# The second product in single steps of three steps ago, with its two halves staggered

**Profile.** The page is one execution under the profiler, slowest core; times in us unless marked ns, Lnnn a source line. Parts: engine busy times, 40 slices in busy tenths (PEclk is TensorE's granted clock), DMA queues, the critical chain, the costliest instruction groups (busy, mean ns, idle before and its releaser), DMA issues.

```text
span 2273.7 us, 60952 instructions
## 1 busy us (share of the span) xinstructions
PE 2257.8 (99%) x25632; PEld 2032.8 (89%) x25632; DVE 1686.8 (74%) x1796; ACT 1221.9 (54%) x1456; POOL 28.8 (1%) x29
## 2 busy tenths in 40 slices
PE   7999999999999999999999999999999999999999
PEld 6898989999999999999999998989898989898988
DVE  7877777777777777777777777777777777777755
ACT  4555555555555555555555555555555555555544
POOL 5000000000000000000000000000000000000000
PEclk9999999999999999999999999999999999999999
DMA  6201011010111111110101101011111111010010
GB/s 155 46 18 33 16 32 32 18 30 16 32 32 26 22 24 25 32 32 16 32 16 32 32 16 32 16 32 32 23 25 20 28 32 31 17 32 17 22 25 15
DMA packets 310847, 66.56 MB, mean 29 GB/s; under 512 B 271904, under 2 KB 308768, under 8 KB 310816
## 3 DMA queue, kind: packets, MB, share of 16 engines
q1 hardware_dynamic: 310816, 66.10, 13.9%
HBM read 40.89 MB, written 25.17 MB: 29 GB/s over the span
## 4 chain that ended last, share of the span: by engine, by line
PE 98%; DVE 1%; SPq 0%; DMA 0%; issue 0%; ACT 0%
PE py L492 34%; PE ph L387 26%; PE ph L400 21%; PE py L496 15%; PE py L494 1%; PE py L498 1%; PE ph L389 0%; PE ph L402 0%; DMA x_squares<-in_x 0%; SPq L229 0%; PE py L414 0%; DVE g L750 0%; DVE a_rest L771 0%; DVE g_lo L759 0%; SPq L236 0%
## 5 line engine op out<-in xcount | busy, mean ns | idle before, releaser
L494 PE MATMUL py<-wout,g_hi 64*128 64x384 f32 x4096 | 1178.9, 354 | 0.0
L492 PE MATMUL py<-wout,g_hi 64*128 64x384 f32 x4096 | 1178.6, 354 | 0.0
L498 PE MATMUL py<-wout,g_lo 64*128 64x192 f32 x4096 | 1010.4, 247 | 0.0
L496 PE MATMUL py<-wout,g_lo 64*128 64x192 f32 x4096 | 1010.3, 247 | 0.0
L574 ACT ACTIVATE act<-ph 128x1024 f32<-128x1024 f32 x512 | 521.0, 1018 | 680.9 <-PE ph L402 673.5
L496 PEld LDWEIGHTS py<-wout,g_lo 64*128 64x128 f32 x4096 | 768.0, 187 | 12.1
L498 PEld LDWEIGHTS py<-wout,g_lo 64*128 64x128 f32 x4096 | 768.0, 188 | 0.0
L492 PEld LDWEIGHTS py<-wout,g_hi 64*128 64x128 f32 x4096 | 753.2, 184 | 12.2 <-DVE g_lo L759 0.3
L494 PEld LDWEIGHTS py<-wout,g_hi 64*128 64x128 f32 x4096 | 753.2, 184 | 0.0
L759 DVE TENSOR_TENSOR g_lo<-g,g_hi 128x1024 fp32r<-128x1024 f32 x512 | 624.8, 1220 | 126.2 <-ACT g_hi L568 122.9
L752 DVE SCALAR_TENSOR_TENSOR g<-ph,act 128x1024 f32<-128x1024 f32 x256 | 312.6, 1221 | 216.9 <-ACT act L574 216.9
(11 more groups left out here) (104 smaller groups left out, 3423.2 us busy)
## 6 DMA issues: line engine op xcount, KB each, us to landing
x_squares<-in_x SPq DMA_DIRECT2D x256, 64.0 KB, 2.2
raw_in<-mid_dram SPq DMA_DIRECT2D x248, 64.0 KB, 2.3
mid_dram<-mid SPq DMA_DIRECT2D x32, 384.0 KB, 2.6
out_y<-raw_out SPq DMA_DIRECT2D x31, 384.0 KB, 2.7
raw_out<-in_moe_w_out SPq DMA_DIRECT2D x8, 384.0 KB, 4.7
raw_in<-in_moe_w_in SPq DMA_DIRECT2D x8, 256.0 KB, 3.3
raw_in<-in_moe_w_in SPq DMA_DIRECT2D x16, 128.0 KB, 3.7
conv<-mid_dram SPq DMA_DIRECT2D x8, 64.0 KB, 2.4
```

Source lines behind the costliest of these rows:

```text
L492: nc.tensor.matmul(py[:, c_0, 0:2 * channels], g_hi[low, s, toks_0], w[low, f, :], start=start, stop=False)
L494: nc.tensor.matmul(py[:, c_1, 0:2 * channels], g_hi[high, s, toks_1], w[high, f, :], start=start, stop=False)
L496: mm_0 = nc.tensor.matmul(py[:, c_0, 0:channels], g_lo[low, s, toks_0], w[low, f, 0:channels], start=False, stop=stop)
L498: mm_1 = nc.tensor.matmul(py[:, c_1, 0:channels], g_lo[high, s, toks_1], w[high, f, 0:channels], start=False, stop=stop)
```

**Old kernel.**

- median of 3 runs: 2275.23 us (2274.69 to 2275.41)
- the profiled execution's own time: 2275.49 us
- its span: 2273.7 us
- TensorE matmul busy: 2257.8 us, 99%
- VectorE busy: 1686.8 us, 74%
- ScalarE busy: 1221.9 us, 54%
- mean granted TensorE clock: 0.998

**Computes.**

```python
out = np.einsum('hk,bskhg->bshg', w, x_unf)      # w: softmax of weight, x_unf: 7 shifted views of x
x = out.reshape(B * S, D)                        # 16384 x 192
h = x @ w_in;  x = (h - np.tanh(h)) @ w_out      # first layer
h = np.maximum(x @ w_in2, 0.0)
return h * h @ w_out2                            # second layer
```

**Modification.**

`LAG` is 3. In each step TensorE takes part a, then the second product of the step three before, then part b. The second product covers one step (two blocks of hidden channels) for each pair of token groups, and within a block the high half takes g_lo first and g_hi second while the low half takes g_hi first and g_lo second. Counts of semaphores follow, and some work of ScalarE and VectorE moves by one step.

```diff
@@ -52,7 +52,7 @@
 DMA = 16
 SQUARE = 32
 G_BUFS = 4
-LAG = 2
+LAG = 3
 
 
 def conv_ffn_ffn(nc, x, weight, w_in_1, w_out_1, w_in_2, w_out_2, out):
@@ -464,10 +464,10 @@
 
 
                 if first_use:
-                    q = quarters - 1 if layer and j == 4 else j // q_steps
+                    q = quarters - 1 if layer and j >= 4 else j // q_steps
                     pe.wait_ge(weights_ready[layer], W_PARTS * (q + 1))
                 pe.wait_ge(g_lo_ready, n + 1)
-                w, parts = wout[layer], 3 * n
+                w, parts = wout[layer], 6 * n
                 for i, (c_0, c_1) in enumerate(((0, 1), (2, 3), (1, 0), (3, 2))):
                     opens = j == 0 and i < 2
                     if isinstance(n, int) and n == 0 and i == 0:
@@ -482,47 +482,50 @@
                         pe.wait_ge(g_used, 2 * n)
                     else:
                         pe.wait_ge(out_part, parts + (0, 0, 2, 4)[i])
-                    for f in range(PER_STEP * j, PER_STEP * (j + 2)):
-                        if i == 0 and f == PER_STEP * (j + 1):
-                            pe.wait_ge(g_lo_ready, n + 2)
+                    for f in range(PER_STEP * j, PER_STEP * (j + 1)):
                         s, at = f // PER_STEP % G_BUFS, f % PER_STEP * TILE
                         toks_0 = slice(at + c_0 * P, at + (c_0 + 1) * P)
                         toks_1 = slice(at + c_1 * P, at + (c_1 + 1) * P)
                         start, stop = opens and f == 0, i >= 2 and f == blocks - 1
+                        if start:
+                            nc.tensor.matmul(py[:, c_1, 0:2 * channels], g_hi[high, s, toks_1], w[high, f, :],
+                                             start=True, stop=False)
+                        else:
+                            nc.tensor.matmul(py[:, c_1, 0:channels], g_lo[high, s, toks_1], w[high, f, 0:channels],
+                                             start=False, stop=False)
                         nc.tensor.matmul(py[:, c_0, 0:2 * channels], g_hi[low, s, toks_0], w[low, f, :],
                                          start=start, stop=False)
-                        nc.tensor.matmul(py[:, c_1, 0:2 * channels], g_hi[high, s, toks_1], w[high, f, :],
-                                         start=start, stop=False)
+                        if start:
+                            mm_1 = nc.tensor.matmul(py[:, c_1, 0:channels], g_lo[high, s, toks_1],
+                                                    w[high, f, 0:channels], start=False, stop=False)
+                        else:
+                            mm_1 = nc.tensor.matmul(py[:, c_1, 0:2 * channels], g_hi[high, s, toks_1], w[high, f, :],
+                                                    start=False, stop=stop)
                         mm_0 = nc.tensor.matmul(py[:, c_0, 0:channels], g_lo[low, s, toks_0], w[low, f, 0:channels],
                                                 start=False, stop=stop)
-                        mm_1 = nc.tensor.matmul(py[:, c_1, 0:channels], g_lo[high, s, toks_1],
-                                                w[high, f, 0:channels], start=False, stop=stop)
                     if i < 3:
+                        mm_1.then_inc(out_part, 1)
                         mm_0.then_inc(out_part, 1)
-                        mm_1.then_inc(out_part, 1)
-                mm_0.then_inc(g_used, 2)
-                mm_1.then_inc(g_used, 2)
+                mm_1.then_inc(g_used, 1)
+                mm_0.then_inc(g_used, 1)
 
             def round_of(t, base):
 
 
                 peeled = isinstance(t, int)
-                for two in range(0, 2 * steps, 2):
-                    layer = two // steps
-                    for k in (two, two + 1):
-                        split, tile = ((in_split, t), (mid_split, t - 1))[layer] if k % steps == 0 else (None, None)
-                        into_hidden_a(layer, k % steps, base + k, split, tile, first_use=peeled and t == layer)
-                    for k in (two, two + 1):
-                        into_hidden_b(layer, k % steps, base + k)
-                    n = base + two - LAG
-                    if two < LAG:
+                for k in range(2 * steps):
+                    layer, n = k // steps, base + k - LAG
+                    split, tile = ((in_split, t), (mid_split, t - 1))[layer] if k % steps == 0 else (None, None)
+                    into_hidden_a(layer, k % steps, base + k, split, tile, first_use=peeled and t == layer)
+                    if k < LAG:
                         first = peeled and t == 1
-                        out_of_hidden(0 if first else 1, steps - LAG + two, n, first_use=first)
-                    elif two < steps + LAG:
-                        out_of_hidden(0, two - LAG, n, before=2 * t - 1 if two == LAG else None)
+                        out_of_hidden(0 if first else 1, steps - LAG + k, n, first_use=first)
+                    elif k < steps + LAG:
+                        out_of_hidden(0, k - LAG, n, before=2 * t - 1 if k == LAG else None)
                     else:
-                        out_of_hidden(1, two - LAG - steps, n, before=end_1(t) if two == LAG + steps else None,
+                        out_of_hidden(1, k - LAG - steps, n, before=end_1(t) if k == LAG + steps else None,
                                       first_use=peeled and t == 1)
+                    into_hidden_b(layer, k % steps, base + k)
 
 
             pe.wait_ge(head_of_ready, 5)
@@ -537,29 +540,27 @@
             conv_rest(0)
             first_of_hidden()
             conv_rest(1)
-            for two in range(2, steps, 2):
-                for k in (two, two + 1):
-                    into_hidden_a(0, k, k, first_use=True)
-                for k in (two, two + 1):
-                    into_hidden_b(0, k, k)
-                out_of_hidden(0, two - LAG, two - LAG, first_use=True)
+            for k in range(2, steps):
+                into_hidden_a(0, k, k, first_use=True)
+                if k >= LAG:
+                    out_of_hidden(0, k - LAG, k - LAG, first_use=True)
+                into_hidden_b(0, k, k)
             round_of(1, step_1(1))
             with pe.Fori(2, last) as t:
                 round_of(t, step_1(t))
             round_of(last, step_1(last))
 
-            for two in range(0, steps + LAG, 2):
-                if two < steps:
-                    for k in (two, two + 1):
-                        split, tile = (mid_split, last) if k == 0 else (None, None)
-                        into_hidden_a(1, k, step_2(last) + k, split, tile, ops=0)
-                    for k in (two, two + 1):
-                        into_hidden_b(1, k, step_2(last) + k, ops=0)
-                n = step_2(last) + two - LAG
-                if two < LAG:
-                    out_of_hidden(1, steps - LAG + two, n)
+            for k in range(steps + LAG):
+                if k < steps:
+                    split, tile = (mid_split, last) if k == 0 else (None, None)
+                    into_hidden_a(1, k, step_2(last) + k, split, tile, ops=0)
+                n = step_2(last) + k - LAG
+                if k < LAG:
+                    out_of_hidden(1, steps - LAG + k, n)
                 else:
-                    out_of_hidden(1, two - LAG, n, before=end_2(last - 1) if two == LAG else None)
+                    out_of_hidden(1, k - LAG, n, before=end_2(last - 1) if k == LAG else None)
+                if k < steps:
+                    into_hidden_b(1, k, step_2(last) + k, ops=0)
 
 
         @block.scalar
@@ -640,7 +641,7 @@
                 round_in_rest(t)
 
             def copy_low(steps_done, dst):
-                sc.wait_ge(out_part, 3 * steps_done)
+                sc.wait_ge(out_part, 6 * steps_done)
                 copy(dst[:, 0:2, :], py[:, 0:2, channels:2 * channels], out_copied)
                 sc.wait_ge(g_used, 2 * steps_done)
                 copy(dst[:, 2:4, :], py[:, 2:4, channels:2 * channels], out_copied)
@@ -678,18 +679,17 @@
                     if peeled and t == 1 and steps + k in second_steps:
                         round_second_weights(second_steps.index(steps + k))
                     if peeled and t == 1:
-                        if k == 5:
+                        if k == 6:
                             round_mid(0)
                     else:
                         if k == 0:
                             round_mid(t - 1)
-                    if k == 5 and not (peeled and t == last):
+                    if k == (6 if peeled and t == 1 else 5) and not (peeled and t == last):
                         copy_x(t + 1)
-                    if k == 13:
-                        if peeled and t == last:
-                            round_mid(t, ops=0)
-                        else:
-                            round_in(t + 1)
+                    if k == 13 and not (peeled and t == last):
+                        round_in(t + 1)
+                    if k == 14 and peeled and t == last:
+                        round_mid(t, ops=0)
```

(17 more changed lines are left out.)

**Outcome.** New time over old: 1.1459, so slower.

The changed kernel takes 2606.68 us (median of 4 runs, 2605.47 to 2607.51) against 2275.26 us before: 1.1459 times as long, 95% interval 1.1444 to 1.1473. That is 331 us slower, above the range of the forecast. The profiled execution has a span of 2604.8 us and a mean granted clock of 0.965, where before it had 2273.7 us and 0.998.

A forecast was written before the change was run, and what follows sets the result against it. The prediction took TensorE to set the end, second products 51% and first products 47%. From 2275 us it added 220 for hand-overs and 27 for round ends, less 28 for staggering: 2494, predicted as 2495 us, range 2370 to 2540.

The forecast's parts named there:

- The wait at the hand-over: Where py passes to the next layer: TensorE stands 3.5 us at each of 63 hand-overs, 220 us in all.
- a chain of six durations: From the crossed part's last pair: 0.23 us to activation, 1.03 for it, g 1.22, g_hi 1.06, copy 0.49, sum 0.55.
- The wait at the round's end: Two transposes of 0.69 us now precede the next operands: perhaps 0.9 us a round, 27 us in all.
- The stagger: Staggered halves in second-product groups of four matmuls: 7 ns saved a group, 28 us in all; nothing to about 160 us possible.
- the sum itself: Whole kernel: 2275 + 220 (hand-overs) + 27 (round's end) - 28 (staggering) = 2494 us.

**Why the prediction was right on the direction and wrong on the size.**

The main cause of the slowdown is the hand-over of the accumulators: 292 of the 331 us. With three steps of lag and single steps, a layer's last second product runs just before the crossed part of step 2, and the next layer's first one only a crossed part and a first part later. The copy and the sum that empty `py` stood behind ScalarE's and VectorE's work on step 2, which cannot begin before that crossed part. TensorE stood 63 times, 200 us in all, and ran at half clock behind 48 of these stands. With the copy and the sum moved ahead of that work, and nothing else, the kernel took 2314.18 us instead of 2606.68.

- The wait at the hand-over, forecast from a chain of six durations at 3.5 us and 220 us in all: right. One such wait measures 3.37 us and all together 200.
- The wait at the round's end, for two transposes that stand ahead of the next operands, forecast at 27 us: right. With the transposes one step earlier, on top of the copy and the sum moved ahead, the kernel took 24.0 us less, and 30 of 33 waits were gone.
- The stagger, forecast to save 28 us: nothing. In the kernel before by itself it gave 2275.63 against 2274.51 us, and without it a kernel in single steps took 2288.92 against 2290.18. Why it saves nothing no run shows. What fits is that each half still streams the same 576 columns and takes the same two weight loads, and that the two halves were already served side by side: in the trace of before their loads start 0.01 us apart. The Trainium skill, "TensorE: Matmul & The Clock Gate", section "The mechanism" of its part on packing, says that weight loads for different row groups overlap with running matmuls. The trace of before agrees with it: at 1002.58 us a load of the low half starts while the high half's matmul, begun at 1002.56 us, runs.
- The step that failed is the sum itself: it counted the time in which TensorE stands and took every matmul behind it at its usual length. The clock was no term at all. Behind 50 stands, 48 of them hand-overs, TensorE ran at half clock, for three microseconds and more in the one shown, and this cost 89 us of its busy time against 3 before. With the waits gone the granted clock was 0.998 again. With the waits filled by repeated matmuls it stayed at 1.00 behind every hand-over. With those of the second layer alone filled, the 32 matmuls behind a hand-over took 2.2 us there each time, and up to 4.4 us at half clock behind the first layer's, which still waited. The Trainium skill, "TensorE: Matmul & The Clock Gate", section "What's actually happening", says that the clock is released by activity and falls back to half when the engine idles; the trace agrees, though only part of the waits were followed by a fall.

Added up: 200 + 24.0 + 86 + 15 (what is left when both waits are moved out of the way) = 325 of 331 us. With 86 us of clock in the sum, no saving by the stagger and those 15 us, the forecast of 2494 us would have been 2623.

What stays open: why 15 us are left with both waits gone. Nine of them are three waits for operands, two in round 1 and one before the last layer, and some 3 to 5 us lie in the rounds between, in which weight loads stand for the sum; no run took either away. Open too is a total that shows the price of the clock alone, as both kernels that filled the waits brought a pause of their own.

**What to carry to other kernels.**

When a consumer is moved closer to the producer that shares its accumulators, look first at what empties them, and where that stands in its engine's queue: work that needs a later product must not stand ahead of it. A stand of TensorE is to be priced with the matmuls behind it, which may run at half clock: here 200 us of waits brought 86 us more. And a lag that gives one dependency more time may take it from another: count the window of each.

**What was unexpected of the hardware.**

- The clock fell behind some waits and not behind others of about the same length: after one of 3.37 us it was at 0.50 for three 1-us stretches, and after the next, 2.99 us, it stayed at 1.00. In the kernel with the second layer's waits filled, it fell behind 26 of the first layer's 31 waits and held behind 5, all of them some 3.4 us long (the first 3.77).
- A longer loop on TensorE, 60 matmuls more a round to fill both waits, or 30 to fill one, brought a pause of some 2 us at the top of most rounds (57.8 and 62.4 us in 28 each). The instruction queue's packets (q8, with MB and share) rose with it from 26 to 279 and 278. With 60 more:

```profile
q8 instruction: 279, 4.57, 0.7%
```
